# Attention steps merged in pairs, normalization sums as one matmul each, the root spread through memory, and a reordered seam

**Trace summary.** The page is one execution under the profiler, slowest core; times in us unless marked ns, Lnnn a source line. Parts: engine busy times, 40 slices in busy tenths (PEclk is TensorE's granted clock), DMA queues, the critical chain, the costliest instruction groups (busy, mean ns, idle before and its releaser), DMA issues.

```text
span 788.7 us, 15897 instructions
## 1 busy us (share of the span) xinstructions
PE 769.3 (98%) x6492; PEld 703.2 (89%) x6492; DVE 426.5 (54%) x781; ACT 274.4 (35%) x655; POOL 229.9 (29%) x268
## 2 busy tenths in 40 slices
PE   5799999999999999999999999999999999999998
PEld 5699999999999999999999999997888888888886
DVE  5978654434643344553443332467578575666654
ACT  5665422222123223223222221456333434423322
POOL 5266653143343224334223313003111111111111
PEclk9999999999999999999999999999999999999999
DMA  9882440220440121251010001632003002010010
GB/s 195 234 261 52 86 104 2 53 59 2 86 87 31 24 43 47 49 94 46 14 25 31 2 13 52 249 105 84 1 0 108 1 0 81 1 54 0 1 54 27
DMA packets 115912, 48.49 MB, mean 61 GB/s; under 512 B 95616, under 2 KB 104832, under 8 KB 115840
## 3 DMA queue, kind: packets, MB, share of 16 engines
q1 hardware_dynamic: 115840, 47.49, 23.6%
HBM read 38.03 MB, written 9.44 MB: 60 GB/s over the span
## 4 chain that ended last, share of the span: by engine, by line
PE 95%; DVE 2%; ACT 1%; issue 1%; DMA 0%; POOL 0%; POOLq 0%; SPq 0%
PE psY L936 27%; PE psH L919 27%; PE psH L970 12%; PE psY L989 12%; PE psA L952 6%; PE psA L852 2%; PE psA L824 2%; PE psA L776 1%; PE psA L803 1%; PE psA L835 1%; PE psA L789 1%; PE psA L862 1%; DVE mixin L1471 1%; PE psA L878 0%; PE psA L870 0%
## 5 line engine op out<-in xcount | busy, mean ns | idle before, releaser
L1534 DVE SCALAR_TENSOR_TENSOR h_lo<-psH,h_hi 128x288 fp32r<-128x288 f32 x128 | 58.1, 454 | 224.3 <-ACT h_hi L1247 224.3
L936 PE MATMUL psY<-h_hi,w_hi 128*128 128x288 f32 x512 | 160.2, 313 | 0.0
L919 PE MATMUL psH<-xc_hi,w_hi 128*128 128x288 f32 x512 | 155.6, 304 | 2.8 <-DVE xc_lo L1409 2.8
L919 PE MATMUL psH<-xc_lo,w_hi 128*128 128x288 f32 x512 | 151.8, 296 | 0.0
L919 PE MATMUL psH<-xc_hi,w_lo 128*128 128x288 f32 x512 | 151.7, 296 | 0.0
L936 PE MATMUL psY<-h_hi,w_lo 128*128 128x288 f32 x512 | 150.7, 294 | 0.0
L936 PE MATMUL psY<-h_lo,w_hi 128*128 128x288 f32 x512 | 150.7, 294 | 0.0
L1247 ACT ACTIVATE h_hi<-psH 128x288 fp32r<-128x288 f32 x128 | 52.5, 410 | 239.1 <-PE psH L919 239.1
L750 POOL TENSOR_TENSOR relu_k<-relu_k 128x512 f32<-128x512 f32 (+1 forms) x40 | 38.8, 969 | 251.1 <-ACT relu_k L1210 251.1
L936 PEld LDWEIGHTS psY<-h_hi,w_hi 128*128 128x128 f32 x512 | 96.0, 188 | 5.5 <-issue 2.7
L919 PEld LDWEIGHTS psH<-xc_hi,w_hi 128*128 128x128 f32 x512 | 96.9, 189 | 4.4 <-issue 3.1
(11 more groups left out here) (171 smaller groups left out, 1371.1 us busy)
## 6 DMA issues: line engine op xcount, KB each, us to landing
w_raw<-in_moe_w_ch_dram SPq DMA_DIRECT2D x8, 1024.0 KB, 7.8
v_win<-in_v_dram SPq DMA_DIRECT2D x84, 56.0 KB
x_scratch<-x SPq DMA_DIRECT2D x8, 576.0 KB, 3.5
out_dram<-gate SPq DMA_DIRECT2D x18, 256.0 KB, 2.2
raw<-in_q_dram SPq DMA_DIRECT2D x112, 36.0 KB, 2.2
raw<-in_k_dram SPq DMA_DIRECT2D x96, 36.0 KB, 1.9
v_raw<-in_v_dram SPq DMA_DIRECT2D x12, 288.0 KB
x_sh<-x_scratch SPq DMA_DIRECT2D x3, 1026.0 KB, 5.8
```

Of the source, the lines that this page charges most:

```text
L919: ins = mm(psH[:, m % 2, 0:N], ws[a][:, kt, f * P:(f + 1) * P], xx[bb][:, kt], start=(kt == 0 and i == 0), stop=(kt == KT - 1 and i == 2))
L936: ins = mm(psY[:, d, 0:N], ws[a][:, f, d * P:(d + 1) * P], hs[bb][:, m % 2], start=(f == 0 and i == 0), stop=(f == NF1 - 1 and i == 2))
L1534: nc.vector.scalar_tensor_tensor(out=h_lo[:, m % 2], in0=psH[:, m % 2, 0:N], scalar=0.0, in1=h_hi[:, m % 2].bitcast(F32), op0=ALU.max, op1 ...
```

**Old kernel.**

| | before |
|---|---|
| time, median of 3 | 791.78 us (791.64 to 792.34) |
| the profiled execution's own time | 790.87 us |
| its span | 788.7 us |
| PE busy | 769.3 us (98%) |
| DVE busy | 426.5 us (54%) |
| ACT busy | 274.4 us (35%) |
| POOL busy | 229.9 us (29%) |
| chain that ended last | PE 95%, DVE 2%, ACT 1%, issue 1% |
| up and down products of the first block in that chain (L919, L936) | 27% and 27% |
| granted TensorE clock | 0.9 or more in all 40 slices |

**Task.**

```python
def _attn_ref(q, k, v):                      # q, k, v: [4, 8, 576, 64] fp32
    factor = 4; scale = 1.0 / np.sqrt(D)
    def sm_attn(qq, kk, vv):
        s = scale * np.matmul(qq, kk.transpose(0, 1, 3, 2))
        a = np.exp(s - np.max(s, axis=-1, keepdims=True))
        return np.matmul(a / (np.sum(a, axis=-1, keepdims=True) + 1e-09), vv)
    q_d = q.reshape(B, H, S // 4, factor, D).mean(axis=3)     # k_d, v_d alike
    out_up = np.repeat(sm_attn(q_d, k_d, v_d), factor, axis=2)
    mask = np.abs(pos[:, None] - pos[None, :]) < factor
    scores = np.where(mask, scale * np.matmul(q, k.transpose(0, 1, 3, 2)), -1000000000.0)
    # softmax of scores as in sm_attn, times v: out_local
    return out_up + out_local

def _moe_ref(x, g_ln, w_ch1, w_ch2):         # x: [4, 576, 512]; w_ch1: [512, 2048]
    mu = np.mean(x, axis=-1, keepdims=True)
    var = np.mean((x - mu) ** 2, axis=-1, keepdims=True)
    xn = (x - mu) / np.sqrt(var + 1e-06) * g_ln
    return x + np.maximum(xn @ w_ch1, 0.0) @ w_ch2

def _moe2_ref(x, mu_k, mu_r, w_k, w_v, w_r): # w_k: [512, 1024]; w_r: [512, 512]
    xk = mu_k * x + (1.0 - mu_k) * x_prev    # x_prev: x one token earlier, zero at the start
    xr = mu_r * x + (1.0 - mu_r) * x_prev
    k = np.maximum(xk @ w_k, 0.0)
    return (1.0 / (1.0 + np.exp(-(xr @ w_r)))) * (k * k @ w_v)
```

**Modification.**

- The steps S of windows 0 and 1, AV of windows 1 and 2, and the two OD of a later unit become one step each. The matmuls are the same; the two parts are written side by side in the pair of banks. `probT` gets a second buffer, as both turned windows must be there at once. The slots are set anew, and the readers' lags with them. Unit 0 keeps single steps.
- The mean's sums are one matmul over 288 columns instead of three over 96. The variance's sums are also one matmul of ones with all 288 columns, so the same sum stands in every row; VectorE takes each token's own value out with the identity and a sum over the free axis.
- The step R is gone: the root is stored to memory by one DMA (one word per token) and loaded back to all partitions by another, 3 and 5 slots behind V.
- At the seam, the second pair of the first tile's own mixed inputs moves from hidden block 1 to block 2 and those of tile 1 move back accordingly; ScalarE makes two of the high parts ahead of the scaling of the next ones; `mixin` is placed at another offset.

```diff
@@ -72,11 +72,19 @@
     LATER = [(2, "Sd", 0), (4, "Sd", 1),
-             (6, "S", 0), (7, "PdT", 0), (9, "S", 1), (10, "OD", 0), (11, "PdT", 1), (12, "S", 2), (13, "OD", 1),
-             (14, "PT", 0), (16, "AV", 0), (17, "PT", 1), (19, "AV", 1), (20, "PT", 2), (22, "AV", 2), (24, "M", 0)]
-    OWN = [(0, "V", 0), (8, "R", 0)]
-    OWN_FIRST = [(2, "V", 0), (10, "R", 0)]
+             (6, "PdT", 0), (8, "S", 0), (10, "PdT", 1), (12, "S", 2), (13, "OD", 0),
+             (14, "PT", 0), (16, "AV", 0), (17, "PT", 1), (19, "PT", 2), (21, "AV", 1), (24, "M", 0)]
+    TOGETHER = {("S", 0): (0, 1), ("AV", 1): (1, 2), ("OD", 0): (0, 1)}
+    def parts_of(kind, u, n):
+        return TOGETHER.get((kind, n), (n,)) if u else (n,)
+    OWN = [(0, "V", 0)]
+    OWN_FIRST = [(2, "V", 0)]
+    ROOT_OUT, ROOT_IN = 3, 5
     BEHIND = 2
...
@@ -119,18 +136,25 @@
-    DVE_WORK = {"Sd": [("top_d", 0), ("sum_d", 2)],
-                "S": [("mask", 0), ("sum_p", 3)], "AV": [("x_out", 0)], "M": [("centre", 0), ("lo_x", 1)],
-                "V": [("var", 0)]}
-    ACT_WORK = {"Sd": [("exp_d", 1)], "S": [("exp", 2)],
-                "PdT": [("pdt_out", 0)], "PT": [("pt_out", 0)], "OD": [("od_out", 0)],
-                "M": [("hi_x", 0), ("square", 1)], "R": [("rs_out", 0)]}
-    POOL_WORK = {"Sd": [("norm_d", 2)], "S": [("sub", 0), ("norm", 3)], "AV": [("x_sum", 0)],
-                 "M": [("sq_sum", 2)], "V": [("rstd", 0)]}
+    DVE_WORK = {("Sd", 0): [("top_d", 0, 0), ("sum_d", 0, 2)], ("Sd", 1): [("top_d", 1, 0), ("sum_d", 1, 2)],
+                ("S", 0): [("mask", 0, 0), ("mask", 1, 0), ("sum_p", 0, 3), ("sum_p", 1, 4)],
+                ("S", 2): [("mask", 2, 0), ("sum_p", 2, 3)],
+                ("AV", 0): [("x_out", 0, 0)], ("AV", 1): [("x_out", 1, 0), ("x_out", 2, 0)],
+                ("M", 0): [("centre", 0, 0), ("lo_x", 0, 1)], ("V", 0): [("var", 0, 0)]}
+    ACT_WORK = {("Sd", 0): [("exp_d", 0, 1)], ("Sd", 1): [("exp_d", 1, 1)],
+                ("S", 0): [("exp", 0, 2), ("exp", 1, 3)], ("S", 2): [("exp", 2, 2)],
+                ("PdT", 0): [("pdt_out", 0, 0)], ("PdT", 1): [("pdt_out", 1, 0)], ("OD", 0): [("od_out", 0, 0)],
+                ("PT", 0): [("pt_out", 0, 0)], ("PT", 1): [("pt_out", 1, 0)], ("PT", 2): [("pt_out", 2, 0)],
+                ("M", 0): [("hi_x", 0, 0), ("square", 0, 1)]}
+    POOL_WORK = {("Sd", 0): [("norm_d", 0, 2)], ("Sd", 1): [("norm_d", 1, 2)],
+                 ("S", 0): [("sub", 0, 0), ("sub", 1, 0), ("norm", 0, 3), ("norm", 1, 4)],
+                 ("S", 2): [("sub", 2, 0), ("norm", 2, 3)],
+                 ("AV", 0): [("x_sum", 0, 0)], ("AV", 1): [("x_sum", 1, 0), ("x_sum", 2, 0)],
+                 ("M", 0): [("sq_sum", 0, 2)], ("V", 0): [("rstd", 0, 0)]}
...
-        found = [(lag, what, u, n) for s, kind, u, n in later for what, lag in table.get(kind, []) if s + lag == slot]
+        found = [(lag, what, u, x) for s, kind, u, n in later for what, x, lag in table.get((kind, n), []) if s + lag == slot]
         return [x[1:] for x in sorted(found, key=lambda x: x[0])]
...
@@ -214,7 +238,7 @@
         x_sh = sb(L, "x_sh", [P, 2, KT, NMAX + 1])
-        sb(L, "before_mix", [P, (-nc.sbuf_base % LINE) // 4])
+        sb(L, "before_mix", [P, (LINE - nc.sbuf_base % (2 * LINE)) % (2 * LINE) // 4])
         mixin = sb(L, "mixin", [P, KT, NMAX])
...
@@ -229,7 +253,7 @@
         prob = sb(ctx, "prob", [P, 3, 4 * SD])
-        probT = sb(ctx, "probT", [P, 8 * GU])
+        probT = sb(ctx, "probT", [P, 2, 8 * GU])
...
@@ -434,6 +457,12 @@
             return prob_slot("S", u, n)[0:ROWS, 0:H * RB].rearrange("p (h c) -> p h c", c=RB)[:, :, 0:KB]
+        def local_place(kind, u, n, cols):
+            i = place_of[kind, u, n]
+            at = parts_of(*steps[i]).index(n) * KT * cols
+            return pairs[pair_at(i)][:, :, at:at + KT * cols].rearrange("p a (j c) -> p a j c", c=cols)
...
@@ -455,9 +484,9 @@
         def mix_parts(c, f):
-            own = [KT + 2 * f, KT + 2 * f + 1] if c == 0 and f < KT // 2 else []
+            own = {0: [KT, KT + 1], 2: [KT + 2, KT + 3]}.get(f, []) if c == 0 else []
             if c == 0:
-                after = {1: [0], 2: [1, 2]}.get(f, [f] if f > 2 else [])
+                after = {2: [0], 3: [1, 2], 4: [3], 5: [4, 5], 6: [6], 7: [7]}.get(f, [])
             else:
...
@@ -534,6 +563,17 @@
                              w_ch2[512 * j:512 * (j + 1), :].rearrange("(a p) e -> p a e", p=P)).then_inc(w2_in[j], 16)
+            def store_rstd(u):
+                sp.wait_ge(rstd_made, u + 1)
+                with nc.allow_non_contiguous_dma(reason="one word per token"):
+                    sp.dma_start(od_scr[u, 0:N].rearrange("(a y) -> y a", y=W), rstd[0:W]).then_inc(rs_stored, 16)
+            def load_rstd(u):
+                sp.wait_ge(rs_stored, 16 * (u + 1))
+                if u >= 1:
+                    sp.wait_ge(y_used, KT * u)
+                sp.dma_start(rs_b[:], od_scr[u:u + 1, 0:N].to_broadcast([P, N])).then_inc(rs_in, 16)
...
@@ -589,12 +629,19 @@
                 for kind, u, n in steps_at(slot):
-                    if kind == "AV" and NW_U * u + n + 2 < NWIN:
-                        load_window(NW_U * u + n + 2)
+                    for part in parts_of(kind, u, n):
+                        if kind == "AV" and NW_U * u + part + 2 < NWIN:
+                            load_window(NW_U * u + part + 2)
                 if slot >= SLOTS and slot % SLOTS == 1:
                     store_x2(slot // SLOTS - 1)
+                for kind, u, _ in steps_at(slot - ROOT_OUT):
+                    if kind == "V":
+                        store_rstd(u)
+                for kind, u, _ in steps_at(slot - ROOT_IN):
+                    if kind == "V":
+                        load_rstd(u)
                 if slot == SLOTS * (NU - 1) + 2:
-                    sp.wait_ge(av_done, NWIN)
+                    sp.wait_ge(av_done, count_by("AV", NU))
                     sp.wait_ge(x_made, NWIN)
...
@@ -695,11 +742,9 @@
                 pool.wait_ge(var_made, u + 1)
-                chain(nc.gpsimd.tensor_tensor(rstd[0:W], var_e[0:W], neg_half[0:W], ALU.pow))
                 if u >= 1:
-                    pool.wait_ge(rs_done, u)
-                nc.gpsimd.tensor_tensor(diag[0:W], ident[0:W, 0:W].unsqueeze(1).to_broadcast([W, NW_U, W]),
-                                        rstd[0:W].unsqueeze(2).to_broadcast([W, NW_U, W]), ALU.mult).then_inc(diag_made, 1)
+                    pool.wait_ge(rs_stored, 16 * u)
+                nc.gpsimd.tensor_tensor(rstd[0:W], var_e[0:W], neg_half[0:W], ALU.pow).then_inc(rstd_made, 1)
...
@@ -814,15 +860,18 @@
                 wait_bank_out(pe, i)
-                for j in range(KT):
-                    for par in range(2):
-                        rows = slice(D * par, D * par + D)
-                        for bl in range(BLOCKS):
-                            q0, nq = n * W + bl * BQ, (RB if bl + 1 < BLOCKS else BQ)
-                            k0 = first_key(w, bl)
-                            ins = mm(pairs[pair_at(i)][RB * bl:RB * bl + nq, par ^ bl, j * KB:(j + 1) * KB], qT[rows, j, q0:q0 + nq],
-                                     kT[rows, j, k0:k0 + KB], start=True, stop=True, skip_group_check=True)
+                for part in parts_of("S", u, n):
+                    w = NW_U * u + part
+                    place = local_place("S", u, part, KB)
+                    for j in range(KT):
+                        for par in range(2):
+                            rows = slice(D * par, D * par + D)
+                            for bl in range(BLOCKS):
+                                q0, nq = part * W + bl * BQ, (RB if bl + 1 < BLOCKS else BQ)
+                                k0 = first_key(w, bl)
+                                ins = mm(place[RB * bl:RB * bl + nq, par ^ bl, j], qT[rows, j, q0:q0 + nq],
+                                         kT[rows, j, k0:k0 + KB], start=True, stop=True, skip_group_check=True)
                 ins.then_inc(s_done, 1)
...
@@ -838,45 +887,35 @@
                 i = place_of["AV", u, n]
-                w = NW_U * u + n
-                pe.wait_ge(pt_out, w + 1)
-                wait_vw(pe, w)
+                for part in parts_of("AV", u, n):
+                    pe.wait_ge(pt_out, NW_U * u + part + 1)
+                    wait_vw(pe, NW_U * u + part)
                 wait_bank_out(pe, i)
-                pt = turned_place("PT", u, n)
-                for j in range(KT):
-                    for par in range(2):
-                        for bl in range(BLOCKS):
-                            row = RB * (par ^ bl)
-                            keys = slice(row, row + KB)
-                            at = j * ROWS + bl * RB
-                            ins = mm(pairs[pair_at(i)][D * par:D * par + D, bl, j * BQ:(j + 1) * BQ],
-                                     vw_slot(w)[keys, bl, j, :], pt[keys, at:at + BQ], start=True, stop=True, skip_group_check=True)
```

(137 more changed lines are left out.)

**Predicted.** The prediction took TensorE to bound the kernel where the change acts. Its terms, 6.5 (merging) + 3.8 (root) + 1.1 (mean) + 2.0 (seam) = 13.4 us, took 791.8 to 778.4 us; it predicted 778.5 us, range 774 to 785.

**Effect.** The change made the kernel 0.44% faster, less than a third of what was forecast.

What follows compares the result with a forecast made beforehand.

Steps and rivals of the forecast that it cites:

- TensorE bounds the kernel, so what leaves it leaves the time: Later units: waits pass from one TensorE piece to the next without a gap, so time removed from TensorE shortens the kernel.
- the terms for merging, mean and root: Savings forecast over the units: 6.5 us for merged steps, 1.1 us for the mean, 3.8 us for the dropped spread root.
- Merging saves 0.31 us each: Scores and the two values steps of later units: each merge saves about 0.31 us; 3 merges in 7 units, 6.5 us.
- The mean saves 0.16 us and the variance costs nothing: Normalization: mean matmul 0.48 against 0.64 us, 1.1 us over 7 units; variance as one 288-column matmul, no change.
- The two DMAs have most of a unit before the root is used, so they cost nothing: Normalization: the root's store and load through memory were to add no cost.
- The seam gives 2.0 of the 2.6 us that TensorE waited there: Low part of the first hidden blocks: moving VectorE's mixing work behind it gives 2.0 us back of 2.6 us waited.
- Double steps have no further price: Merged steps of later units: the sum counted only their savings, with no added cost for doubled steps.
- VectorE's added work has slack, so it costs nothing: Normalization: the work added to VectorE was to cost no time.
- The rival that I named: Merged local values' readout before the mean: TensorE waits 2.3 us in each of 7 units, 16 us, ending at 794 us; slower 0.04.

**Why the prediction was wrong.**

Forecast were 778.5 us, 13.4 us less than before; measured were 788.07 us against 791.81, 3.7 us less. The main cause of the measured outcome is that the root's way through memory made the queue that issues all transfers stand still. Its load waits, in that queue, until its store has landed, and each load behind it waits along. In the last unit that put the issue of w_k, the first weights of the last block, 10 us back; TensorE waited 4.8 us for it and then lost 2.7 us at half the clock, 7.5 us in all. With the root's load moved behind the weights' issues, by one number, the kernel took 781.46 us instead of 788.07. With the root's way through memory put alone into the kernel before, it took 797.51 us instead of 791.40.

Point by point:

- TensorE bounds the kernel, so what leaves it leaves the time: right in the undisturbed units. They went from 63.29 to 61.76 us, 1.53 us less, where the terms for merging, mean and root had 0.93 + 0.16 + 0.48 = 1.57. That the sum fits so well is partly luck: the merges gave less than their term and a new wait took 0.2 us, and small gains elsewhere made up for it.
- Merging saves 0.31 us each: right for the scores (2 x 0.61 to 1.08 us, and 0.2 us of the next product once less, 0.3 us). Counted from the start of a step to the start of what follows the product behind it, the coarse values saved 0.29 us and the local values 0.24, so the three merges together some 0.84 us a unit, not 0.93.
- The mean saves 0.16 us and the variance costs nothing: right (0.64 to 0.48 us a unit; 4.7 to 5.2 us in total).
- The two DMAs have most of a unit before the root is used, so they cost nothing: this is the step that failed. The root itself did come in time. What I left out is what else stands in the same queue behind its load. From the store's issue to the load's it took 7.1 to 12.1 us, eight times, and the longest was in the last unit, behind 2 MB of shifted inputs and ahead of the weights. So the term that stood at nothing cost 7.2 us there, from the last variance step to the first product of the last block (50.6 us before, 57.8 after).
- The seam gives 2.0 of the 2.6 us that TensorE waited there: near in size (2.2 us measured up to the second down product, in the kernel after and in both kernels built from it), but read wrongly. Only 1.92 us of the 2.6 stood in the seam, and all of it went; the other 0.67 us stood in the kernel's last tile and stayed. The reordering was not run by itself.
- Double steps have no further price: missed by a smaller sum. The double values step waited 0.9 and 1.8 us for a window issued behind eight raw loads. With that window issued first as well, both waits vanished and the kernel took 778.35 us. In one unit TensorE also waited 0.4 us (1.5 to 1.7 us in the two kernels with the root's load further back) for ScalarE's copy of the doubled coarse values.
- VectorE's added work has slack, so it costs nothing: missed by 1.1 us. VectorE's part of the variance grew from one instruction of 0.15 us to three, 1.1 us in all, and in six units TensorE waited 0.2 us each for the exponential of the coarse scores behind it; this stayed.
- Not foreseen, in the kernel's favour: the new offset of the mixed inputs, about 1 us.
- The rival that I named, TensorE waiting for the double values' readout before the mean, did not happen: no such wait is in the profile.

With the transfers' issue order mended in two places the same change is worth 791.40 - 778.35 = 13.1 us; the issue order, as made, had cost 788.07 - 778.35 = 9.7 us of it. That this is so near the sum of 13.4 us is partly luck. In that kernel's trace the span is 12.3 us shorter: 9.6 us up to the last block's first product, where the terms for merging, mean and root had 11.4; 2.2 in the seam; 1.2 behind it, where the sum had nothing and the offset acts; less 0.7 lost ahead of the first variance step.

The Trainium skill, DMA: Bandwidth & Descriptors, section Anatomy of one DMA — SWDGE (gpsimd) path, says that DMA engines do not wait on semaphores; the wait is held by the sequencer that issues, before dispatch. The trace agrees: it was SyncE's queue that stood at the root's load, eight times and 62.0 us in all, and w_k, which did not need the store, was issued only 0.4 us behind that load, at 496.89 us. The same section puts the fixed cost of a transfer that GpSimd issues near 2 us, most of it the receipt of the last write. Here SyncE issues, and a store of 1.1 KB in single words kept its successor waiting for 7 to 12 us, from issue to issue, so for this shape behind this traffic the measurement decides.

**What to carry to other kernels.**

A transfer that waits in an issue queue is paid for by everything issued behind it: before a round trip through memory is put into a queue, list what follows there and when each of those loads is needed, above all at the place where a new stage's weights are loaded. Slots in such a queue are only an order: the queue runs ahead to its next wait, so the load was made harmless by standing behind the urgent ones, though it still waited as long. And when TensorE's small steps are merged or dropped, look again at the loads whose deadline moves forward with them.

**What the runs showed of the hardware.**

- A wait costs more than its length, but not always. Behind waits of 4.8 and 6.5 us the granted clock was 0.50 and 2.7 and 2.9 us more were lost. With the root's load further back, TensorE waited 1.69 us for a window and the clock fell too, as the stages behind that wait show; that unit took 65.06 us. In the kernel as changed, the same wait was 1.77 us, the clock stayed at 1.00 and the unit took 63.67. In the kernel before a wait of 1.92 us in the seam was followed by a clock of 1.00. With the root's load further back (us, then busy us and records of PE, PEld, DVE, ACT and POOL, granted clock, DMA share, GB/s):

```profile
334.00:336.00 2.00, 1.70 (x67) 1.68 (x68) 0.50 (x2) 0.00 (x0) 0.00 (x0) 0.87 0.45 73
336.00:338.00 2.00, 2.00 (x10) 2.00 (x10) 0.66 (x3) 0.00 (x0) 1.64 (x4) 0.50 0.46 75
```

- A clock of 1.00 on a page can mean that nothing was recorded. From 20 to 40 us the page has 0.59 for the kernel after and 1.00 for the kernel before, but the profile of the latter has no record of the clock up to 41.4 us. The lengths of one matmul tell more (min/median/max ns, then first and last start us). Local values in the first unit's own attention, in the kernel before, where nothing is recorded; the same in the kernel after, at a recorded 1.00; and those of later units in the kernel before, at a recorded 1.00:

```profile
L852 PE MATMUL psY<-probT,vw_first x32: 303/303/340, 22.3 to 23.1; 56*64 56x48 f32 x32
```

```profile
L904 PE MATMUL psY<-probT,vw_first x32: 218/218/254, 22.1 to 22.5; 56*64 56x48 f32 x32
```

```profile
L852 PE MATMUL psA<-probT,v_win x672: 218/218/253, 76.4 to 465.8; 56*64 56x48 f32 x168
```

303 ns is also what this matmul takes in the kernel after from 28 to 32 us, at a recorded 0.50. So at 22 us the kernel before ran at the lower level and the kernel after did not, and from 28 to 32 us both did: the 1.00 against 0.59 is no loss of the kernel after. The first variance step starts at 42.5 us in both.
- With `mixin` and, 8 KB behind it, mix0 (the first tile's mixed inputs) starting at a multiple of 256 bytes, the matmuls that stream mix0 took 394 ns; 128 bytes further on they took 389. Why was not tried.
